# Gated last layer of a fused attention, routing and MLP kernel: gate and value sums signalled apart, the first rows split in quarters, the weight pieces, the last norm and the last output tiles reordered

**Trace summary.** How to read it: one execution, slowest core, us unless ns; L and a number is a source line. 1 busy time by engine, 2 the same in 40 slices (tenths; PEclk the granted TensorE clock), 3 DMA queues, 4 the chain that set the end, 5 groups by cost and what they waited for, 6 DMA issues and landing times.

```text
span 1106.4 us, 23091 instructions
## 1 busy us (share of the span) xinstructions
PE 1060.3 (96%) x7160; PEld 937.0 (85%) x7161; DVE 742.5 (67%) x1249; ACT 484.6 (44%) x972; POOL 202.9 (18%) x196
## 2 busy tenths in 40 slices
PE   5889999999999989999999999999999999999996
PEld 2367777777776889999999989999999999999995
DVE  8965555565655745775646479977777777777764
ACT  6987767677776343654444243221211212112111
POOL 2035525252540231221212000010010100100101
PEclk9999999999999989999999999999999999999998
DMA  4973643735531581773523180020000100100000
GB/s 138 293 227 83 179 111 84 204 82 118 168 69 33 176 292 52 201 201 50 201 50 88 59 257 1 22 58 0 28 28 0 57 0 0 57 0 0 29 1 29
DMA packets 87126, 103.11 MB, mean 93 GB/s; under 512 B 49536, under 2 KB 60800, under 8 KB 87088
## 3 DMA queue, kind: packets, MB, share of 16 engines
q1 hardware_dynamic: 83056, 89.27, 28.9%
q0 software_dynamic: 4032, 13.37, 4.3%
HBM read 77.25 MB, written 25.37 MB: 93 GB/s over the span
## 4 chain that ended last, share of the span: by engine, by line
PE 86%; DVE 5%; issue 3%; DMA 2%; ACT 2%; POOL 1%; SPq 0%; DVEq 0%; ACTq 0%; POOLq 0%
PE psum L1721 25%; PE psum L1737 12%; PE psum L1237 10%; PE psum L1246 10%; PE psum L443 8%; PE psum L562 7%; PE psum L547 6%; PE psum L267 3%; PE psum L575 2%; DVE f_eg L1676 1%; PE psum L1223 1%; DMA bias_ihj<-b_res 1%; DMA f_vraw<-fv 1%; ACT a_pr L672 0%; PE psum L1282 0%
## 5 line engine op out<-in xcount | busy, mean ns | idle before, releaser
L1676 DVE RECIPROCAL f_eg<-f_eg 128x384 f32<-128x384 f32 x72 | 183.2, 2545 | 0.0
L1643 ACT ACTIVATE f_eg<-psum 128x384 f32<-128x384 f32 x72 | 35.4, 492 | 330.9 <-PE psum L1721 330.9
L611 DVE CUSTOM_DVE_ANT_0 a_sc<-psum,a_bias 128x576 f32<-128x576 f32 x144 | 108.1, 753 | 79.9 <-PE psum L443 60.2
L1721 PE MATMUL psum<-f_x,f_ghi 128*128 (+1 forms) x576 | 147.8, 337 | 2.3 <-DVE f_eg L1680 1.1
L1721 PE MATMUL psum<-f_x,f_vhi 128*128 (+1 forms) x576 | 146.1, 334 | 0.0
L672 ACT ACTIVATE a_pr<-a_sc,a_nmax 128x576 f32<-128x576 f32 x144 | 111.6, 775 | 39.3 <-DVE a_nmax L611 32.8
L1721 PEld LDWEIGHTS psum<-f_x,f_ghi 128*128 128x128 f32 x576 | 105.7, 188 | 9.2 <-issue 2.6
L547 PE MATMUL psum<-ident,a_pr 128*128 128x128 f32 x720 | 102.5, 273 | 2.3 <-ACT a_pr L672 1.6
L1721 PEld LDWEIGHTS psum<-f_x,f_vhi 128*128 128x128 f32 x576 | 104.0, 188 | 0.0
L443 PE MATMUL psum<-a_khi,a_qs 128*128 128x288 f32 x320 | 102.5, 337 | 1.0 <-DVE a_nmax L611 0.7
L1611 POOL DMA_INDIRECT out<-f_ob,f_cols x18 | 17.5, 974 | 466.8 <-ACT f_ob L1629 463.5
(11 more groups left out here) (240 smaller groups left out, 2355.8 us busy)
## 6 DMA issues: line engine op xcount, KB each, us to landing
e_raw<-ew SPq DMA_DIRECT2D x16, 1024.0 KB, 9.7
bias_ihj<-b_res SPq DMA_DIRECT2D x36, 288.0 KB, 2.8
a_qraw<-q SPq DMA_DIRECT2D x32, 288.0 KB, 5.3
a_kraw<-k SPq DMA_DIRECT2D x32, 288.0 KB, 5.8
a_bias<-bias_ihj SPq DMA_DIRECT2D x16, 576.0 KB, 6.9
xn_t<-e_yn SPq DMA_DIRECT2D x8, 576.0 KB
a_v<-v SPq DMA_DIRECT2D x32, 128.0 KB, 2.4
x_tokens<-a_xp SPq DMA_DIRECT2D x64, 64.0 KB, 1.7
```

The lines of the kernel that those rows point to most:

```text
L611: e.tensor_tensor_reduce(sc[:, h, :].rearrange("p (a s) -> p a s", a=2), s_ps[:, h, :, 0:HALF], bias[:, 2 * s + h, :].rearrange("p (c s) - ...
L1643: e.activation(self.eg[:, k % 2, :], self.g_ps[k % 2][:, 0:CHUNK], ACT.Exp, scale=-1.0).then_inc(self.s_e, 1)
L1676: e.reciprocal(x, x).then_inc(self.s_c, 1)
L1721: mm = e.matmul(acc[:, 0:CHUNK], a, b, start=(q == 0 and i == 0), stop=(q == KD - 1 and i == 2))
```

**Timings so far.**

| what | before |
|---|---|
| time, median of 3 runs | 1107.94 us (1107.51 to 1108.87) |
| the profiled execution | 1108.25 us, span 1106.4 us |
| TensorE busy | 1060.3 us (96%) |
| VectorE busy | 742.5 us (67%) |
| ScalarE busy | 484.6 us (44%) |
| chain that ended last | TensorE 86%, VectorE 5%, issue 3%, DMA 2%, ScalarE 2% |
| one step of the last layer in that chain | 24 matmuls of `inner` 4.18 us, 9 of `outer` 2.08 us |
| 10 us stretches from 640 and from 650: TensorE busy | 9.49 and 8.90 us |
| from 700 to 720 us: TensorE busy | 19.28 us |

**Task.**

```python
def _moe2_ref(x, w_gate, w_val, w_out, rms_g):      # x: 2304 tokens x 512; d_ff = 1536
    rms = np.sqrt(np.mean(x * x, axis=-1, keepdims=True) + 1e-06)
    xn = x / rms * rms_g
    g = xn @ w_gate
    silu = g * (1.0 / (1.0 + np.exp(-g)))
    val = xn @ w_val
    return (silu * val @ w_out).astype(np.float32)

def reference(**kwargs):
    attn_out = _attn_ref(...)                        # 4 x 8 heads x 576 x 64, bias from positions
    x = attn_out as (2304 tokens, 512)
    x = _moe_ref(x, ...)                             # 8 experts, top 1, relu, d_ff = 1024
    return _moe2_ref(x, ...)                         # the stage that the change touches
```

**Change tried.**

- The gate sums of a slice are signalled as soon as they are there (`s_g`), and the value sums by a semaphore of their own (`s_v`), for which VectorE waits only before its last multiply. ScalarE's exp waits for the gate sums alone.
- The first 384 tokens are split in four quarters instead of two halves.
- The second group's value piece, split ahead of step 0 before, is split in step 1; its output piece moves from step 1 to step 4, and the others follow, the last one in step 9.
- The squares, their sum, and the root and norm of the experts' last block move from steps 7, 8 and 9 of the first chunk to steps 2, 3 and 4 of the second. GpSimd waits for the sorted indices after it has declared the output tiles free. The output tiles take another place in memory.
- The last two `outer` go tile by tile: slices 10 and 11 of tile 0, then of tile 1, then of tile 2, each with its own signal.
- The wait for the last scatter is SyncE's instead of GpSimd's.

```diff
-    DUE = {1: (5,), 2: (6,), 3: (7,), 4: (8,), 5: (9,), 6: (10,), 7: (11,)}
+    DUE = {1: (4,), 2: (6,), 3: (7,), 4: (5,), 5: (8,), 6: (9,), 7: (10,), 9: (11,)}
-    LAST_SQUARES, LAST_SUM, LAST_ROOT = 7, 8, 9
+    LAST_SQUARES, LAST_SUM, LAST_ROOT = 2, 3, 4
...
-        self.ob = place("f_ob", [P, self.TPC, DM])
+        self.ob = [arena.at(f"f_ob{t}", [P, DM], arena.SLAB + 61440 + 2048 * t) for t in range(2)] + [place("f_ob2", [P, DM])]
...
     def first_x_lo(self, e):
         hi, lo, raw = self.x_of(0)
-        n = KD * CHUNK // 2
-        for half in range(2):
-            cut = slice(half * n, half * n + n)
-            e.wait_ge(self.s_xh, self.sem.at(self.s_xh, half + 1))
+        for q in range(KD):
+            cut = slice(q * CHUNK, (q + 1) * CHUNK)
+            e.wait_ge(self.s_xh, self.sem.at(self.s_xh, q + 1))
             e.tensor_tensor(lo[:, cut], raw[:, cut], hi[:, cut].bitcast(f32), ALU.subtract).then_inc(self.s_xl, 1)
...
     def last(self, c, k, e, at, do):
         if k == at and not isinstance(c, int):
-            with e.If(c == 0):
+            with e.If(c == 1):
                 do()
...
     # gpsimd
-        e.wait_ge(self.s_cols, sem.at(self.s_cols, 16))
         for c in range(NCH):
             if c:
                 e.wait_ge(self.s_st, sem.at(self.s_st, 16 * self.TPC * c))
             e.sem_inc(self.s_free, 1)
+            if c == 0:
+                e.wait_ge(self.s_cols, sem.at(self.s_cols, 16))
...
-        e.wait_ge(self.s_st, sem.at(self.s_st, 16 * NT))      # now at the end of sync
...
     # scalar, step
-            e.wait_ge(self.s_gv, sem.at(self.s_gv, n + 1))
+            e.wait_ge(self.s_g, sem.at(self.s_g, n + 1))
...
-        self.split_hi(e, *self.ORDER[self.EARLY], copy)       # split_lo in vector likewise
         self.each_inner(e, step)
...
     # vector, step
             e.wait_ge(self.s_c, sem.at(self.s_c, n * 3 + 3))
+            e.wait_ge(self.s_v, sem.at(self.s_v, n + 1))
             e.tensor_tensor(x, self.v_ps[k % 2][:, 0:CHUNK], x, ALU.mult).then_inc(self.s_a, 1)
...
     # tensor, inner
-            for w, acc in (("g", self.g_ps[f % 2]), ("v", self.v_ps[f % 2])):
+            for w, acc, done in (("g", self.g_ps[f % 2], self.s_g), ("v", self.v_ps[f % 2], self.s_v)):
...
-            mm.then_inc(self.s_gv, 1)
+                mm.then_inc(done, 1)
...
+        def last_outers():
+            for t in range(self.TPC):
+                for f in (KFF - 2, KFF - 1):
+                    e.wait_ge(self.s_alo, sem.at(self.s_alo, (NCH - 1) * KFF + f + 1))
+                    mm = outer_tile(f, t)
+                mm.then_inc(self.s_end, 1)
...
-        outer(NCH - 1, KFF - 2)
-        outer(NCH - 1, KFF - 1)
+        last_outers()
```

More of the change, by code:

```diff
@@ L39 @@
                e_xs e_xt e_xh e_xl e_h e_hh e_hl e_o e_sq e_yc e_pre e_ss e_rt e_inv e_ys e_st e_fold
-               f_te f_tc f_ta f_tal f_tlo f_tb f_to f_tst f_tgv f_tx""".split()
+               f_te f_tc f_ta f_tal f_tlo f_tb f_to f_tst f_tg f_tv f_tx""".split()
     def __init__(self, nc, ctx):
@@ L1466, in __init__ @@
             sem("f_s" + n) for n in ("x0", "x", "xh", "xl", "cols", "end", "st"))
-        self.s_gv, self.s_e, self.s_c, self.s_a, self.s_ah, self.s_alo, self.s_b, self.s_ob, self.s_free = (
-            sem.loop("f_t" + n) for n in ("gv", "e", "c", "a", "al", "lo", "b", "o", "st"))
+        self.s_g, self.s_v, self.s_e, self.s_c, self.s_a, self.s_ah, self.s_alo, self.s_b, self.s_ob, self.s_free = (
+            sem.loop("f_t" + n) for n in ("g", "v", "e", "c", "a", "al", "lo", "b", "o", "st"))
         self.g_ps, self.v_ps = [banks.h[0][:, :], banks.x[0][:, :]], [banks.h[1][:, :], banks.y[:, 3, :]]
@@ L1540, in x_lo @@
         hi, lo, raw = self.x_of(c)
-        e.wait_ge(self.s_xh, self.sem.at(self.s_xh, c + 2))
+        e.wait_ge(self.s_xh, self.sem.at(self.s_xh, c + KD))
         e.tensor_tensor(lo, raw, hi.bitcast(f32), ALU.subtract).then_inc(self.s_xl, 1)
@@ L1583, in sync @@
             self.load(e, n)
-        e.wait_ge(self.s_xh, sem.at(self.s_xh, 2))
+        e.wait_ge(self.s_xh, sem.at(self.s_xh, KD))
         e.wait_ge(ex.s_xl, sem.at(ex.s_xl, used * NSUB + NSUB))
@@ L1593, in sync @@
         for c in range(2, NCH):
-            e.wait_ge(self.s_xh, sem.at(self.s_xh, c + 1))
-            e.wait_ge(self.s_gv, sem.at(self.s_gv, (c - 1) * KFF))
+            e.wait_ge(self.s_xh, sem.at(self.s_xh, c + KD - 1))
+            e.wait_ge(self.s_v, sem.at(self.s_v, (c - 1) * KFF))
             self.load_x(e, c)
+        e.wait_ge(self.s_st, sem.at(self.s_st, 16 * NT))
     def gpsimd(self, e, used):
@@ L1611, in gpsimd @@
                 e.indirect_dma_start(self.out, bass.IndirectOffsetOnAxis(ap=self.cols[:, c * self.TPC + t:c * self.TPC + t + 1], axis=0),
-                                     self.ob[:, t, :], None).then_inc(self.s_st, 16)
-        e.wait_ge(self.s_st, sem.at(self.s_st, 16 * NT))
+                                     self.ob[t][:, :], None).then_inc(self.s_st, 16)
     def scalar(self, e, used):
@@ L1628, in outputs @@
                     e.wait_ge(self.s_end, sem.at(self.s_end, t + 1))
-                e.activation(self.ob[:, t, :], self.o_ps[t], ACT.Copy).then_inc(self.s_ob, 1)
+                e.activation(self.ob[t][:, :], self.o_ps[t], ACT.Copy).then_inc(self.s_ob, 1)
         def high(n, k):
@@ L1690, in vector @@
         ex.result(e, used)
-        self.split_lo(e, *self.ORDER[self.EARLY])
         self.each_inner(e, step)
@@ L1707, in inner @@
             if f == 0:
-                e.wait_ge(self.s_xl, sem.at(self.s_xl, c + k // KFF + (1 if first else 2)))
+                e.wait_ge(self.s_xl, sem.at(self.s_xl, 1 if first else c + k // KFF + KD))
             if f % 3 == 0:
@@ L1713, in inner @@
                 e.wait_ge(self.s_a, sem.at(self.s_a, n - 1))
-            for w, acc in (("g", self.g_ps[f % 2]), ("v", self.v_ps[f % 2])):
+            for w, acc, done in (("g", self.g_ps[f % 2], self.s_g), ("v", self.v_ps[f % 2], self.s_v)):
                 for q in range(KD):
-                    if first and w == "g" and q == KD // 2:
-                        e.wait_ge(self.s_xl, sem.at(self.s_xl, 2))
+                    if first and w == "g" and q:
+                        e.wait_ge(self.s_xl, sem.at(self.s_xl, q + 1))
                     hi, lo = (p[:, q, f % 3 * P:f % 3 * P + P] for p in self.pieces[w, f // 3])
@@ L1721, in inner, with outer_tile @@
                         mm = e.matmul(acc[:, 0:CHUNK], a, b, start=(q == 0 and i == 0), stop=(q == KD - 1 and i == 2))
-            mm.then_inc(self.s_gv, 1)
+                mm.then_inc(done, 1)
+        def outer_tile(f, t):
+            hi, lo = (p[:, f % 3, :] for p in self.pieces["o", f // 3])
+            q = slice(t * P, (t + 1) * P)
+            ah, al = self.ahi[:, f % 3, q], self.alo[:, f % 3, q]
+            for i, (x, y) in enumerate(((ah, hi), (ah, lo), (al, hi))):
+                mm = e.matmul(self.o_ps[t], x, y, start=(f == 0 and i == 0), stop=(f == KFF - 1 and i == 2))
+            return mm
         def outer(c, f):
-            n = c * KFF + f
-            e.wait_ge(self.s_alo, sem.at(self.s_alo, n + 1))
+            e.wait_ge(self.s_alo, sem.at(self.s_alo, c * KFF + f + 1))
             if f % 3 == 0:
@@ L1731, in outer @@
                 e.wait_ge(self.s_ob, sem.at(self.s_ob, c * self.TPC))
-            hi, lo = (p[:, f % 3, :] for p in self.pieces["o", f // 3])
             for t in range(self.TPC):
[L1734 to L1741, removed]
+                mm = outer_tile(f, t)
+            mm.then_inc(self.s_b, 1)
+        def last_outers():
+            for t in range(self.TPC):
+                for f in (KFF - 2, KFF - 1):
+                    e.wait_ge(self.s_alo, sem.at(self.s_alo, (NCH - 1) * KFF + f + 1))
+                    mm = outer_tile(f, t)
+                mm.then_inc(self.s_end, 1)
         def step(c, k, prep):
```

**Outcome.** The edit saved 0.57% of the run time.

The kernel after took 1101.34 us (median of 4 runs, 1100.71 to 1102.35) and the kernel before, on the same chip, 1107.72 us (4 runs, 1106.88 to 1108.87). The ratio is 0.9943, with a 95% interval from 0.9929 to 0.9956: 6.3 us less, and outside the predicted range.

A forecast was written before the change was run, and what follows sets the result against it. TensorE was taken as the bound in the last layer's steady part, so only its waits, or the end's, for VectorE could go: 1.6 + 0.7 + 2.1 = 4.4 us, 1107.94 - 4.4 = 1103.5 us, range 1102.3 to 1105.3.

The forecast's parts named there:

- The start: Start of the last layer: TensorE's waits for the first low rows (0.5 us) and step 0's product (1.1 us) go, 1.6 us.
- The end of the first chunk: TensorE's 0.7 us wait for the second chunk's low rows goes, as the norm moves to a chunk with no pieces.
- The end: Last exp and VectorE's chain behind it move up about 2.1 us; last scatter issue near 1097.1, 2.1 us less, give or take 0.7.
- The way to the other side: VectorE's added wait in 72 steps lets it fall behind TensorE's 6.26 us, tile order gives back the end: 1108.5 us.

**Why the prediction was wrong.**

Forecast were 1103.5 us with a range of 1102.3 to 1105.3 us; measured were 1101.34 us. The direction was right and so, in the main, was the mechanism of the terms that were summed; the sum was 2 us short, because one term was left out.

**The main cause of the measured gain: waits on VectorE removed from TensorE's path, above all by letting exp start at the gate sums.** From the stage's first matmul to the last scatter issue (the middle part) the kernel took 457.36 us before and 453.06 us after, 4.3 us less; with exp waiting for the value sums again, and all else of the change kept, it took 456.15 us. The prediction's sum was 4.4 us, of which 3.9 us lie in the middle part and 0.5 us ahead of it, where 0.1 us came; so it was near. Its range failed by the second cause.

**The step that failed: the end was taken to be over when the last scatter is issued.** The diff moves the final wait from GpSimd to SyncE, and the prediction gave it no term. Before, GpSimd first waited for the scatter to land and then spent 4.07 us on the drain that closes its program; after, SyncE waits and the drain runs beside the landing. From the last issue's start to the end of the span it took 7.2 us before and 5.3 us after. With the wait put back on GpSimd alone it took 7.2 us again (1103.43 us in all), and with nothing but the wait moved in the kernel before 5.3 us (1105.69 against 1107.07 us). That is 1.9 us, and it is nearly the whole miss: 4.4 + 1.9 = 6.3 us, where 1107.72 - 1101.34 = 6.4 us were measured. (The forecast started from 1107.94 us, which is the other 0.2 us.)

**The start, predicted 1.6 us.** Two waits were to go: 1.1 us for the product of step 0 and 0.5 us for the first low part of the rows. The first did, and brought 0.3 us more than its length (see the last section). The prediction named two causes, that exp waited for both sums and that the value piece's subtraction stood ahead on VectorE. In the kernel before only the second one was binding: exp had ended at 646.8 us, and the add that follows it started at 647.2 us, when the piece was through. The piece in turn hung on its load: in six kernels with the old order TensorE's wait was 0.9 to 1.6 us and followed the landing of that load, with exp waiting for one sum or for two. With the weight pieces alone put back in the old order the middle part was 1.5 us longer. With the piece out of the way the other cause shows: with exp waiting for both sums TensorE waited 0.7 us for the product. So both parts were needed. The second wait hardly went: 0.5 us before, 0.4 us after. About 0.4 us of it is a gap behind the experts' last matmul that stood there with the rows ready as well; quarters shorten the way from the rows to the first matmul by 0.4 us (1.9 us to 1.5), which counts only where TensorE would wait that long. In all about 1.5 us.

**The end of the first chunk, predicted 0.7 us by moving the norm.** The size was near (0.95 us came, 0.7 us of wait and 0.25 us behind it), but the move of the norm was not needed for it; that the term came out is in part luck. Before, VectorE idled 1.66 us for exp in step 9 of that chunk, just ahead of the norm. With the gate sums signalled apart that idle time goes, and the norm fits: with the norm put back in the first chunk the middle part was 453.04 us against 453.06 us, and TensorE did not wait. With the norm moved and exp waiting for both sums TensorE did not wait there either. Either part alone removes the wait; the two together give it once.

**The end, predicted 2.1 us.** The chain behind the last exp did move up by 2.1 us, and the last scatter issue by about 2.0 us. But the prediction held the tile order to be neutral at best. It is not: once VectorE is earlier, TensorE still has 18 matmuls of earlier slices in hand and no longer waits. Slice by slice, the first tile is then complete only after 30 matmuls instead of 24, and the three scatter issues start 0.8 to 0.9 us later; with that order put back, the middle part was 0.81 us longer. In the kernel before, where VectorE was last, going tile by tile gave 0.07 us. The run with the sums apart alone, which gave 1.1 us at the end instead of 2.1, showed it too.

**The way to the other side**, a time of 1108.5 us, was that VectorE's added wait in 72 steps lets it fall behind. It did not: the low parts of two successive pieces start at 655.35 and 661.41 us, steps of 6.06 us against TensorE's 6.27 us.

What stays open is what GpSimd does in 4.07 us of drain, and whether it can be shortened. That was not tried.

**What to carry to other kernels.**

Look at what each engine does behind its last useful instruction: an engine with a long closing drain should not also hold the wait for the last transfer, so give that wait to one whose drain is short (SyncE's took 0.01 us in the kernel after, GpSimd's 4.07 us behind the wait in the kernel before). When an engine awaits two results and needs the first alone for its next step, signal them apart. And after a gain ask again which engine is last: an order of work that was free while another engine was late (all tiles of a slice, then the next slice) can cost as soon as it is not.

**What the runs showed of the hardware.**

GpSimd's drain took 4072 ns wherever GpSimd had waited for the landing first (the kernel before, and the kernel after with the wait put back), and in the kernel after it ended 4.1 us behind the last issue's end, with the scatter still in flight for the first part of it. It is not the time of the transfer: in the kernel before, the DMA engines' share was 0.00 from 1102 us on, through the whole drain. The drains of the other engines in the kernel after were 13 ns on SyncE (134 ns before, where SyncE's program ended at 939.9 us), 597 ns on VectorE and 626 ns on ScalarE. TensorE's record, 3670 ns from 1090.7 us, lies over its own last matmuls.

The Trainium skill, on the page VectorE: DVE Perf Modes, section The DRAIN you can't avoid, tells of drains that the runtime adds in its preamble and postamble, which take a constant 12 ns or so on all five engines. The drains above carry a line of the kernel itself, the end of its block, so they need not be the same kind. SyncE's 13 ns is of that size, GpSimd's 4072 ns is not: for this drain the measurement decides.

The scatter's bar in the timeline ended at 1096.19 us, and SyncE's wait for its landing at 1097.9 us. The Trainium skill, on the page Perfetto Trace Analysis, section DMA Instruction — SWDGE (GPSIMD), says that such a bar ends when the descriptors are written and not when the data has moved; the trace agrees.

A wait on TensorE costs more than the view of waits gives: the 24 matmuls behind one took 4.44 and 4.43 us in the chain of the kernel before, instead of 4.18. The timeline splits this 0.25 us. Where TensorE does not wait, a matmul starts 0.16 us before the record of the one ahead has ended (the last matmul of `outer` at 728.04 us lasts 0.39 us, the next starts at 728.27 us), and behind a wait this overlap is gone. From the first matmul of 24 to the first of the next group it then takes 4.27 us (715.65 to 719.92 us) instead of 4.18 us (728.27 to 732.45 us), a slower start of 0.09 us. The granted clock was 1.00 of 2.4 GHz across both waits, so the clock is not the reason.
